# Zeros scattered to the dropped rows instead of a cleared output, routing placed ahead of its gates, one turn of rows moved

**Profiler page.** One profiled execution on the slowest core, in us unless ns is written; L12 is line 12 of the kernel. 1 busy time (PEld: TensorE's weight loads), 2 busy tenths in 40 slices (PEclk: granted clock), 3 DMA queues, 4 the chain that ended last, 5 costly groups with the idle time before them and its releaser, 6 DMA issues.

```text
span 391.9 us, 7520 instructions
## 1 busy us (share of the span) xinstructions
PE 375.9 (96%) x2864; PEld 340.3 (87%) x2864; DVE 267.2 (68%) x518; ACT 171.1 (44%) x217; POOL 79.5 (20%) x69
## 2 busy tenths in 40 slices
PE   4999999879999999999999999999999999999994
PEld 3888888668998899889989889989989899898983
DVE  2877777772999899999876648665583645647340
ACT  2344543524245324433533536644454555436410
POOL 1010000060331433242515051303122030020202
PEclk9999999999999999999999999999999999999999
DMA  7999999759999999999902189976676476330100
GB/s 268 357 376 380 375 330 404 247 205 390 388 390 389 391 388 379 344 327 364 348 2 74 39 287 387 344 243 225 196 252 228 156 284 200 136 144 1 54 0 35
DMA packets 57267, 101.18 MB, mean 258 GB/s; under 512 B 7684, under 2 KB 19844, under 8 KB 57104
## 3 DMA queue, kind: packets, MB, share of 16 engines
q1 hardware_dynamic: 48032, 86.05, 61.6%
q0 software_dynamic: 4128, 11.04, 8.1%
q10 hardware_dynamic: 5072, 3.61, 2.8%
HBM read 89.58 MB, written 12.68 MB: 261 GB/s over the span
## 4 chain that ended last, share of the span: by engine, by line
PE 92%; DMA 4%; ACT 2%; issue 1%; POOL 0%; SPq 0%; DVE 0%; ACTq 0%; POOLq 0%; DVEq 0%
PE ps_h L1408 39%; PE ps_y L1443 30%; PE ps_s L1275 4%; PE ps_u L1287 3%; PE ps_r L1321 3%; PE ps_o L1308 3%; PE ps_y L1455 3%; PE ps_t L1377 3%; PE ps_o L1300 2%; DMA x_rows<-rows 2%; DMA table<-in_consts 1%; DMA xg<-x_rows,slot_id 1%; ACT w_hi L723 0%; PE ps_e L1368 0%; ACT x_f L728 0%
## 5 line engine op out<-in xcount | busy, mean ns | idle before, releaser
L983 DVE TENSOR_TENSOR w_lo<-raw,w_hi 128x2048 fp32r<-128x2048 f32 x48 | 109.3, 2287 | 24.9 <-ACT w_hi L723 24.5
L723 ACT CAST w_hi<-raw 128x2048 fp32r<-128x2048 f32 x48 | 90.6, 1901 | 7.0 <-PE ps_y L1443 5.7
L1408 PE MATMUL ps_h<-x_f,raw 128*128 128x128 f32 x768 | 89.0, 276 | 1.4 <-ACT x_f L728 1.4
L1408 PEld LDWEIGHTS ps_h<-x_f,raw 128*128 128x128 f32 x768 | 87.8, 192 | 2.8 <-issue 1.0
L1443 PE MATMUL ps_y<-w_hi,h_hi 128*128 128x512 f32 x176 | 71.3, 405 | 0.0
L994 DVE SCALAR_TENSOR_TENSOR h_lo<-ps_h,h_hi 128x512 fp32r<-128x512 f32 x48 | 33.1, 690 | 55.8 <-ACT h_hi L732 55.7
L732 ACT ACTIVATE h_hi<-ps_h 128x512 fp32r<-128x512 f32 x48 | 28.7, 598 | 94.3 <-PE ps_h L1408 94.3
L1443 PE MATMUL ps_y<-w_hi,h_lo 128*128 128x512 f32 x176 | 69.0, 392 | 0.0
L1443 PE MATMUL ps_y<-w_lo,h_hi 128*128 128x512 f32 x176 | 68.6, 390 | 0.0
L536 POOL DMA_INDIRECT xg<-x_rows,slot_id x22 | 31.0, 1410 | 147.3 <-PE ps_t L1377 54.4
L1443 PEld LDWEIGHTS ps_y<-w_hi,h_lo 128*128 128x128 f32 x176 | 33.0, 188 | 7.3
(11 more groups left out here) (177 smaller groups left out, 401.9 us busy)
## 6 DMA issues: line engine op xcount, KB each, us to landing
raw<-in_moe_w SPq DMA_DIRECT2D x64, 1024.0 KB, 7.8
q_t<-in_q_cols SPq DMA_DIRECT2D x16, 192.0 KB, 6.0
k_t<-in_k_cols SPq DMA_DIRECT2D x16, 192.0 KB, 6.0
x_rows<-rows ACTq DMA_DIRECT2D x8, 384.0 KB, 7.5
out<-zero SPq DMA_DIRECT2D x1, 3072.0 KB, 13.1
k_in<-in_k_rows SPq DMA_DIRECT2D x15, 192.0 KB, 6.5
v_in<-in_v_rows SPq DMA_DIRECT2D x15, 192.0 KB, 6.4
w_wide<-w_next SPq DMA_DIRECT2D x1, 2048.0 KB, 15.6
```

Of the source, the lines that this page charges most:

```text
L723: nc.scalar.copy(w_hi[c], raw[:, 4 * job.par + c, :]).then_inc(hi_done[c], 1)
L983: nc.vector.tensor_tensor(w_lo[c], raw[:, 4 * job.par + c, :], w_hi[c].bitcast(F32), ALU.subtract).then_inc(lo_done[c], 1)
L1408: last = pe.matmul(dst, wt[:, kk * QF + fb * P:kk * QF + (fb + 1) * P], xt[:, kk, :], start=(kk == 0 and z == 0), stop=(kk == KD - 1 and z ...
```

**Old kernel.**

| what | before |
|---|---|
| time, median of 3 (lowest to highest) | 394.23 us (393.64 to 394.23) |
| the profiled execution's own time | 393.67 us |
| span of its profile | 391.9 us |
| PE busy | 375.9 us (96%) |
| DVE, ACT, POOL busy | 267.2, 171.1, 79.5 us |
| chain that ended last, by engine | PE 92%, DMA 4%, ACT 2%, issue 1% |
| clear of `out` (3,072 KB, issued at 41.8 us) | 13.1 us from issue to landing |
| granted PE clock | full in all 40 slices |

**Reference program.**

```python
def _moe_ref(x, w_skip, w_gate, w1, w2):          # N, D, E, F = 1536, 512, 8, 1024
    do_compute = x @ w_skip > 0                   # the others are "idle": out = x
    xc = x[do_compute]
    logits = xc @ w_gate
    e_idx = argmax(logits); gate_w = softmax(logits)[e_idx]
    y[mask] = gate_w[mask, None] * (relu(xc[mask] @ w1[e]) @ w2[e])    # per expert e
    out[do_compute] = xc + y

def _moe2_ref(x, w_gate, w1, w2, capacity):       # capacity = N // E * 2 = 384
    ...
    for i in range(N):                            # in order of the tokens
        e = expert_idx[i]
        if counts[e] < capacity:
            keep[i] = True; counts[e] += 1
    out = np.zeros((N, D))
    out[i] = gate_w[i] * (relu(x[i] @ w1[e]) @ w2[e])                  # only where keep[i]
```

**Modification.** The clear of `out` is taken out, and the wait of GpSimd for it. VectorE computes, for each token, its id if it is dropped and an id beyond the table if it is kept; twelve indirect scatters (one for each group of 128 tokens) write zeros with these ids, and out-of-range ids are skipped. In the routing ahead of the loop the gates of the first nine groups are no longer computed ahead of placing these groups: the gates of all twelve come after the last placing. `last_rows` moves from ahead of the gate parts to behind `find_gates` and reads the ids from SBUF. The turn of the third part's first job moves from behind output half 3 to between the halves.

```diff
@@ SyncE, attention
-                if n == 2 * HP:
-                    sp.wait_ge(zeros_set, 1)
-                    sp.dma_start(out.rearrange("(g p) d -> p g d", p=P), repeat(zero[:, 0:DM], 1, G)).then_inc(out_cleared, 16)
@@ GpSimd
+            ids = const("ids").rearrange("p (g v) -> p g v", v=NID)
+            nc.gpsimd.tensor_tensor(token[:], ids[:, :, 0], ids[:, :, 1], ALU.add)
...
+            def scatter_dropped(g):
+
+                nc.gpsimd.indirect_dma_start(
+                    out=out, out_offset=bass.IndirectOffsetOnAxis(ap=dropped[:, g:g + 1], axis=0),
+                    in_=zero[:, 0:DM], in_offset=None,
+                    bounds_check=N - 1, oob_is_err=False).then_inc(dropped_stored, 16)
...
-            pool.wait_ge(out_cleared, 16)
...
                 for job in late[0:3]:
                     hold(pool, turned, late[0].n)
                     gather_late(job)
+                hold(pool, dropped_found, r + 1)
+                for g in range(G):
+                    scatter_dropped(g)
                 win.read(r)
                 hold(pool, idle_out_ready, r + 1)
...
                 hold(pool, idle_stored, r * 32 + 32)
+                hold(pool, dropped_stored, r * 192 + 192)
@@ VectorE, routing ahead of the loop
             ranks(0, EARLY, route, 1)
-            gates(gate, 0, EARLY, route, exp_done[0], 1)
             dve.wait_ge(rank_ready[0], 1)
             place(slots0, P, rank, range(0, EARLY), slots_ready[0])
...
             place(slots0, P, rank, range(EARLY, G), slots_ready[0])
-            gates(gate, EARLY, G, route, exp_done[0], 2)
+            gates(gate, 0, G, route, exp_done[0], 2)
@@ VectorE
             def last_rows(chain):
 
-                found = ps_e[:, 0:NID * E].rearrange("p (v e) -> p v e", v=NID)
-                chain.step(nc.vector.tensor_copy(last_at[:], found[:, 0, E - LATE:]))
-                chain.step(nc.vector.tensor_tensor(last_at[:], last_at[:], found[:, 1, E - LATE:], ALU.add))
+                chain.step(nc.vector.tensor_copy(last_at[:], slot_id0[:, 0, E - LATE:]))
+                chain.step(nc.vector.tensor_scalar(last_at[:], last_at[:], -float(N), None, ALU.add))
...
+            def late_dropped(chain):
+
+                chain.put(nc.vector.tensor_scalar(leaves[:], token[:], float(N), None, ALU.add))
+                chain.done()
+                nc.vector.scalar_tensor_tensor(out=dropped[:], in0=keep[:], scalar=float(N), in1=leaves[:],
+                                               op0=ALU.mult, op1=ALU.add).then_inc(dropped_found, 1)
...
                 find_ids(1, slot_id0, ids_ready[0], chain)
-                last_rows(chain)
                 gate_parts(gate, chain)
                 carry_gates(carried_g, hot_b[:], gates_carried[0])
                 dve.wait_ge(gates_mapped[0], r + 1)
                 find_gates(1, slot_gate0, gates_placed[0], chain)
+                last_rows(chain)
...
                 relu(jobs[E + 1], 1)
+                late_dropped(chain)
                 late_gates(chain)
@@ TensorE
                     output(this, 2, late_count if this.at == E else None)
-                    if this.at != E + 1:
-                        turn(nxt)
+                    turn(nxt)
                     output(this, 3)
-                    if this.at == E + 1:
-                        turn(nxt)
```

More of the change, by code:

```diff
@@ L98 @@
 LATE = 2
-BODY_STEPS = 85
+BODY_STEPS = 86
 def program(nc, q_cols, k_cols, k_rows, v_rows, w_route, moe_w1, moe_w2, moe2_w1, moe2_w2, capacity, consts, out):
@@ L147, in program @@
         keep = sb("keep", [P, G])
+        token = sb("token", [P, G])
+        dropped = sb("dropped", [P, G], I32)
         gate = sb("gate", [P, G])
@@ L283, in program @@
         lg2_in = sem("lg2_in")
-        out_cleared = sem("out_cleared")
+        dropped_found = sem("dropped_found")
+        dropped_stored = sem("dropped_stored")
         state_link = sem("state_link")
```

**Effect.** The edit saved 0.65% of the run time.

| | before | after |
|---|---|---|
| time, median (lowest to highest) | 393.52 us (392.72 to 394.23, 6 runs) | 390.85 us (390.07 to 392.09, 6 runs) |
| ratio, 95% interval | | 0.9935 (0.9914 to 0.9956) |
| span of the profiled execution | 391.9 us | 389.7 us |
| DMA moved in the span | 101.18 MB | 98.04 MB |
| POOL busy | 79.5 us | 100.0 us |

The kernel became faster by 0.65%, some 2.6 us. That is the forecast direction; the median lies 0.15 us under the forecast range. Three views of the kernel after answer to the rows of before.

The account below looks back on a forecast made before the run. The prediction took two stretches to matter: the chain of store and gather between attention and experts, and the start of the third part. It summed 394.2 - 1.5 - 0.65 = 392.1 us, with a range of 391.0 to 393.5.

Parts of the forecast that it names:

- The late store was the clear's doing: Between attention and experts: weights queued behind the 3,072 KB clear delay the last store of rows, which took 5.95 us.
- The store without a backlog: Last store of rows after attention, clear gone: estimated to need about 4 us and land near 75.4.
- The gather starts by the later of store and ids: Before the experts: neither earlier placing nor later last_rows helps by itself; with the store earlier, ids at about 75.8 count.
- The gain at the start of the experts: Between attention and experts: the first gather starts near 76.8 in place of 78.31, 1.5 us gained.
- The moved turn: Start of the third part: the gather lands ahead of the moved turn, hiding the bare 0.59 us copy; 0.65 us gained.
- The scatters of zeros cost nothing: On Pool from 215.4: twelve scatters take some 16 us, push the idle scatters to about 232, and should cost nothing.
- The feared slower case: Before the experts: store stays at 5.95 us, DVE's weight split holds the first gather; about 395.3 us, chance of slower 0.05.
- the base of the sum: Whole kernel: the time before the change, taken as 394.2 us, from which both gains were subtracted.

**Why the direction and mechanism were right, and the time too high.**

**The main cause.** Two waits of TensorE became shorter. The experts start 1.32 us earlier, because attention's last store of rows lands in 2.7 us in place of 5.95 with the clear of `out` gone, and the earlier placing has the ids of the tokens ready sooner, so the first gather of rows starts 1.50 us earlier. And from there to the end of the third part it takes 0.97 us less, because the turn of its first rows moved out of a gap. Together 2.29 us in the two traces, of the 2.6 us that the ratio 0.9935 (0.9914 to 0.9956) gives.

**The late store was the clear's doing: right.** The prediction said that weights queued behind the 3,072 KB clear of `out` kept the DMA engines full when attention's last store of rows was issued. In the four kernels with the clear there the store took 5.0 to 5.95 us to land, in the four without it 2.7 or 2.8. The store without a backlog had been estimated at about 4 us; this did no harm, as the ids then come last. The Trainium skill, page "DMA: Bandwidth & Descriptors", section "Queues, rings and completion order", says that each DMA engine takes turns between the queues that have work for it, packet by packet. By that rule a store shares the engines with a backlog instead of waiting it out, and the trace agrees. These are the DMA queues (packets, MB, share of the 16 engines) in the microsecond from 72.9 to 73.9 us, 1.5 us behind the issue, in the kernel before and then in the changed one; by their bytes q10 is ScalarE's with the store, q1 SyncE's with the weights:

```profile
q10 hardware_dynamic: 236, 0.24, 67.4%
q1 hardware_dynamic: 84, 0.15, 38.5%
```
```profile
q10 hardware_dynamic: 730, 0.22, 91.8%
```

**The gather starts by the later of store and ids: right, and shown.** It starts 0.96 to 1.14 us behind the later of the two in all eight traces. Counted from the issue of the store, taking out the clear alone brings its start from 6.91 to 6.08 us, and placing the ids earlier as well brings it to 5.41. The earlier placing alone brings nothing: with the clear in place and stores that landed alike the gather started at 6.46 us without it and at 6.48 with it. The gain at the start of the experts was forecast as 1.5 us and measured as 1.32: the gather itself did start 1.50 us earlier, but landed in 3.80 us in place of 3.61. Why it took longer is open. Up to the last scatter of results, the clear put back alone cost 0.46 us, the early gates alone 0.46, both 0.88. That these nearly add up is partly luck: with both put back the store landed at 5.49 us, with the clear alone at 5.03.

**The moved turn: right, undersized.** Moving the transposes of the third part's first rows between the output halves was forecast to hide a bare copy, 0.65 us. It brought 0.97 us in the two traces. With the turn alone put back the stretch from the start of the experts to the last scatter is 0.90 us longer. The 0.59 us copy and its hand-offs are the forecast part; the rest is that the first 32 products behind the gap take 3.84 us and without it 3.57. The prediction had no term for this.

**The scatters of zeros cost nothing: right in effect.** They took 20 us of GpSimd, not 16, pushed the scatters of the idle tokens from 227.0 to 235.0 us, and no wait of TensorE names them. With the turn alone put back, the stretch from the start of the experts to the last scatter takes 304.84 us with these scatters, and 304.91 in the kernel before without them. The three that took 2.5 to 2.8 us instead of 1.0 each started 0.35 to 0.62 us behind the start of a weight split of VectorE (2.29 us, two operands from SBUF) and ended about 0.85 us behind its end. The Trainium skill, page "GPSIMD Engine Reference", section "Specifications", names this contention with instructions of VectorE that have two inputs in SBUF; the trace agrees. The feared slower case (a split ahead of the first gather) did not come: the gather started at 76.81 us, the split at 78.30.

**The step that failed is the base of the sum.** The forecast of 392.1 us took its 2.15 us of gains from 394.23 us, the median of three runs. The kernel before then measured 393.52 (6 runs), 392.90 (25 runs) and 393.22 (23 runs). The forecast lies 1.25 us above the measured 390.85. Of this 0.71 us is the base (394.23 against 393.52), and 0.14 us the two gains together: the start came out 0.18 us smaller, the turn 0.32 us larger. The last 0.4 us is in no term; the interval of the ratio, 0.9914 to 0.9956, is 1.7 us wide, so it may be no more than scatter. The page could have warned: the profiled execution took 393.67 us, and three runs that spread over 0.59 us don't fix a base to 0.2%.

**The clock is a possible part of what is left, not a shown one.** The sum had no term for TensorE's granted clock. With the clear, the early placing and the old turn, the profiled execution waited 1.87 us for the first rows, the clock fell to 0.50 (1.2 GHz of 2.4), and 64 products took 9.03 us in place of 7.41. The kernel before had a mean granted clock of 0.993 or less in 10 of 48 runs, with a median of 394.34 us; the other 38 had 392.89. Of the kernels without the clear ahead of the store, none of 27 runs was that low (the changed one 6, early gates put back 9, turn put back 12); of those with the clear there, 1 of 11 (clear alone put back), 0 of 12 (clear and early gates) and 3 of 12 (clear and turn). One such fall in five runs is worth an estimated 1.45 x 10/48, about 0.3 us in the mean. But that the low clocks fell at this place was seen in one trace only. The kernel before itself kept 1.00 there in its trace, with the latest store of all (5.95 us) and a wait of 1.34 us. The Trainium skill, page "TensorE: Matmul & The Clock Gate", section "What's actually happening", has two states of this clock in its table; the windows here show 0.50 and 1.00, with others only where a window spans a switch.

**Not settled.** Why the store's landing under the backlog varies between 5.0 and 5.95 us, why the first gather took 3.6 to 3.9 us, and what shifts the end of attention by up to 1.6 us, was not tried. That last shift is more than half of the gain; it happened to be nil between the two traces that are compared here.

**What to carry to other kernels.**

A transfer that nothing waits for can still hold up a small store that shares the engines: look at the DMA share when the store on the path is issued, not at who waits for the big one. But don't move it into a stretch whose share is already 1.0, where 3 MB cost 7.9 us between the medians, buffers or not; sending only what is needed was the way out. And where a wait ends on the later of two things, an edit of the earlier one alone shows nothing, and an edit of the later one only up to where the other stands (0.83 us of 1.50 here); count both from a common mark, and fix the base with more runs than three when the change is worth half a per cent.

**What the runs showed of the hardware that was not expected.**

- A wait of 1.87 us for the first rows, between filler products and four transposes, was followed by a clock of 0.50 (84 to 86 us), 1.6 us lost; waits of 0.9 to 1.5 us at the same place in seven other traces were not. After a wait of 5.8 us in the weights' stream twelve products took 5.39 us in place of 2.77.
- The store of 384 KB landed in 2.7 to 2.8 us on empty DMA engines and in 5.0 to 5.95 us on full ones.
- The gain of moving a turn out of a gap is more than the gap: the 32 products behind it ran 0.27 us shorter.
- The DMA engines' share was 1.03 over 106 us of the first layer while TensorE showed no wait; with 3 MB more in that stream ScalarE waited 7.9 us for weights, double buffer or not.
